# Router logits by 64-token halves, moved between the output transposes and the products with V

**Profile.** One profiled execution on the slowest core, in us unless ns is written; L12 is line 12 of the kernel. 1 busy time (PEld: TensorE's weight loads), 2 busy tenths in 40 slices (PEclk: granted clock), 3 DMA queues, 4 the chain that ended last, 5 costly groups with the idle time before them and its releaser, 6 DMA issues.

```text
span 1211.9 us, 22788 instructions
## 1 busy us (share of the span) xinstructions
PE 1073.6 (89%) x7073; PEld 950.2 (78%) x7073; DVE 908.9 (75%) x2658; ACT 464.1 (38%) x1137; POOL 434.2 (36%) x420
## 2 busy tenths in 40 slices
PE   5999999301799999999999999999999999999997
PEld 4777777301788888889888988888898889889886
DVE  5777666588688588768876886788588768868874
ACT  4767666101233433333333334332433333343333
POOL 2777000002322552344244325522542343255224
PEclk9999999755799999999999999999999999999999
DMA  5787554102201130122022111301220221113011
GB/s 124 200 213 209 130 125 109 29 0 69 80 18 36 44 113 0 55 67 69 0 78 79 35 35 43 105 9 35 70 87 0 78 79 35 35 43 109 4 44 60
DMA packets 135656, 83.53 MB, mean 69 GB/s; under 512 B 83920, under 2 KB 118736, under 8 KB 135568
## 3 DMA queue, kind: packets, MB, share of 16 engines
q1 hardware_dynamic: 128928, 60.86, 18.5%
q0 software_dynamic: 6640, 21.76, 5.9%
HBM read 70.02 MB, written 12.58 MB: 68 GB/s over the span
## 4 chain that ended last, share of the span: by engine, by line
PE 55%; DVE 18%; issue 6%; ACT 1%; DVEq 0%; POOLq 0%; POOL 0%; ACTq 0%
PE b_bank L1154 18%; PE b_bank L1156 17%; PE b_bank L1155 17%; DVE at_least L1014 4%; DVE onehot L1058 3%; DVE threshold L1013 2%; DVE counts L1016 2%; PE b_bank L1139 2%; PE b_bank L1149 1%; DVE small L999 1%; DVE key L1010 1%; DVE g L1108 1%; DVE key L1007 1%; DVE passed_i L1001 1%; DVE small L1000 1%
## 5 line engine op out<-in xcount | busy, mean ns | idle before, releaser
L876 POOL TENSOR_TENSOR hT_lo<-g,hT_hi 128x384 fp32r<-128x384 f32 x128 | 131.3, 1026 | 378.2 <-ACT hT_hi L931 378.0
L1154 PE MATMUL b_bank<-yT_hi,wi_hi 128*128 128x384 f32 x512 | 179.6, 351 | 0.0
L1156 PE MATMUL b_bank<-yT_hi,wi_lo 128*128 128x384 f32 x512 | 172.2, 336 | 0.0
L1155 PE MATMUL b_bank<-yT_lo,wi_hi 128*128 128x384 f32 x512 | 171.8, 335 | 0.0
L1154 PE MATMUL b_bank<-wo_hi,hT_hi 128*128 128x512 f32 x384 | 153.8, 400 | 0.0
L1156 PE MATMUL b_bank<-wo_hi,hT_lo 128*128 128x512 f32 x384 | 151.4, 394 | 0.0
L1155 PE MATMUL b_bank<-wo_lo,hT_hi 128*128 128x512 f32 x384 | 150.8, 393 | 0.0
L931 ACT ACTIVATE hT_hi<-g 128x384 fp32r<-128x384 f32 x128 | 67.3, 526 | 203.1 <-DVE g L1108 203.1
L1108 DVE SCALAR_TENSOR_TENSOR g<-neg,minus_slope,g 128x384 f32<-128x384 f32 x128 | 79.9, 624 | 68.5 <-ACT neg L928 68.0
L1014 DVE TENSOR_TENSOR at_least<-chosen_value,threshold 128x576 bf16<-128x576 f32 x146 | 115.2, 789 | 6.6 <-DVE threshold L1013 1.8
L927 ACT ACTIVATE g<-b_bank 128x384 f32<-128x384 f32 x128 | 62.2, 486 | 142.1 <-PE b_bank L1156 136.7
(11 more groups left out here) (163 smaller groups left out, 2419.0 us busy)
## 6 DMA issues: line engine op xcount, KB each, us to landing
w_stage<-in_moe_w_dram SPq DMA_DIRECT2D x134, 256.0 KB, 2.8
arena<-in_q_dram SPq DMA_DIRECT2D x24, 256.0 KB, 3.0
arena<-in_k_dram SPq DMA_DIRECT2D x24, 256.0 KB, 3.1
arena<-in_v_dram SPq DMA_DIRECT2D x24, 256.0 KB, 3.7
x_rows<-arena SPq DMA_DIRECT2D x24, 256.0 KB, 2.6
stage<-in_moe_w_in_dram POOLq DMA_DIRECT2D x16, 256.0 KB, 4.3
stage<-in_moe_w_out_dram POOLq DMA_DIRECT2D x16, 256.0 KB, 3.5
arena<-in_v_dram SPq DMA_DIRECT2D x16, 32.0 KB, 2.4
```

The costliest lines, as they stand in the source:

```text
L876: pool.tensor_tensor(hT[1][:, s % 3, :], g32[:, s % 2, :], hT[0][:, s % 3, :].bitcast(F32), ALU.subtract).then_inc(t_gr, 1)
L1154: pe.matmul(dst, stat[0], mov[0], start=first, stop=False)
L1155: pe.matmul(dst, stat[0], mov[1], start=False, stop=False)
L1156: return pe.matmul(dst, stat[1], mov[0], start=False, stop=last_)
```

**Old kernel.**

| what | value |
|---|---|
| time, median of 3 runs | 1210.52 us (1208.27 to 1215.03) |
| the profiled execution's own time | 1213.71 us |
| its span | 1211.9 us |
| TensorE matmuls, busy over the span | 1073.6 us (89%) |
| VectorE, busy over the span | 908.9 us (75%) |
| ScalarE, busy over the span | 464.1 us (38%) |
| from 150 to 180 us: TensorE / VectorE / ScalarE busy | 27.63 / 20.60 / 21.78 us |
| the same stretch, granted TensorE clock | 1.00 |

**Reference program.**

```python
def _attn_ref(q, k, v, n_global, n_local):       # 4 batches, 8 heads, 768 tokens, 64 per head
    scores = scale * np.matmul(q, k.transpose(0, 1, 3, 2))
    ...                                          # bias by distance; keep 8 globals and a window of 96
    a = np.exp(scores)
    a = a / (np.sum(a, axis=-1, keepdims=True) + 1e-09)
    return np.matmul(a, v).astype(np.float32)

def _moe_ref(x, w_gate, w1, w2):                 # x: 3072 x 512, 8 experts
    logits = x @ w_gate
    ...                                          # greedy assignment by logit, with a capacity
    # per expert: relu(x[mask] @ w1[e]) @ w2[e]

def _moe2_ref(x, w_in, w_out, alpha):
    h = x @ w_in
    g = np.maximum(h, 0.0) + alpha * np.minimum(h, 0.0)
    return (g @ w_out).astype(np.float32)
```

**Patch.** The logits of a tile are no longer four matmuls, each with 128 tokens as the stationary matrix, but eight, each with 64 tokens, which fill the lower or the upper 64 partitions of `psS[0]`. They stand behind the transposes of the output, just ahead of the products with V. The waits stay in their places; the signal `s_l` goes with the logits.

```diff
                             if g == 2:
                                 pe.wait_ge(s_const, 1)
-                            for c in range(DC):
-                                last = pe.matmul(psS[0][:, c * 2 * NE:(c + 1) * 2 * NE], OTs[:, c * P:(c + 1) * P], wgz[:, c, :],
-                                                 start=True, stop=True, skip_group_check=True)
-                            last.then_inc(s_l, 1)
                             pe.wait_ge(s_ke, min(g + 2, TT))
                             if g + 1 >= TT:
                                 pe.wait_ge(s_xn, g - 2)
                             transposed(psM, OTs).then_inc(s_ot, 1)
+                            for c in range(DC):
+                                for a in range(2):
+                                    last = pe.matmul(psS[0][a * D:(a + 1) * D, c * 2 * NE:(c + 1) * 2 * NE], OTs[:, c * P + a * D:c * P + (a + 1) * D], wgz[:, c, :],
+                                                     start=True, stop=True, skip_group_check=True)
+                            last.then_inc(s_l, 1)
                         if 1 <= g <= TT:
                             times_v(g - 1)
```

**Effect.** Slower: a run takes 1.2% more time than it did.

With the change the kernel took 1228.22 us (median of four runs, 1223.60 to 1230.29), beside 1212.78 us (1208.27 to 1218.51) for the kernel before: a ratio of 1.012 (the mean of the ratios run by run; the two medians divide to 1.0127), 95% interval 1.0065 to 1.0174. It is slower. Repeated later, beside runs of the kernel before with a median of 1219.81 us, the change came to 1.0090 (1.0073 to 1.0108); the two intervals overlap. Each ratio is taken against runs of the kernel before from the same session, so the ratios compare and the microseconds of different sessions don't.

What follows compares the result with a forecast made beforehand. The prediction took TensorE to bound the attention. Logits no longer covered by the wait for K's copy would add 21 x 0.9 = 19 us, giving 1229 us, between 1220 and 1234.

Steps and rivals of the forecast that it cites:

- the slip: Attention: products, next scores and VectorE's first read come later by the new logits' length; VectorE and ScalarE can't recover it.
- the length of the halves: New logits in the attention: sixteen 64-wide pieces take 0.99 us at most, taken as 0.9 us.
- The prediction's sum: Attention, 21 iterations that both copy a further K and emit logits: 21 x 0.9 = 19 us slower.
- lost cover: TensorE idles about 0.8 us before the output's transposes, logits come on top; this loss is the whole effect.
- the last iterations: Attention iterations without a K copy: claimed to stay as they are.
- The strongest other way: Attention logits: 16-column pieces run in pairs, about 0.25 us in all; 5 us exposed, 1215.5 us; within 0.5% given 0.05.

**Why the prediction was right, and where its sum was off.**

**The cause of the loss is the place.** In the old order the router logits stood between the transposes of K and those of the output. The output's transposes had to wait there in any case for VectorE's copy of K, so that the logits cost nothing. Behind the output's transposes they lie open on TensorE's path, in 21 iterations. Moved there in their old form (0.96 us a tile) they made the kernel 1.71% slower; in the new form (0.65 us) 0.90%, timed beside it, and 1.20% when the change was first timed. The new form in the old place cost nothing (ratio 0.9986). The halves' exposed length makes up 9.9 of the 14.7 us by which the attention grew, as worked out below. The loss grows with the length of what is exposed, which is what the prediction said.

**Right: nobody behind TensorE takes the slip back.** The prediction said that VectorE and ScalarE wait for TensorE there. After the change VectorE waited 0.80 us for the logits and still 1.13 us more for the next scores, and its first read of them slipped by 0.54 us an iteration, as they did; ScalarE stood idle for 2.24 us, in place of 1.71 before, until the products were there. The products of successive tiles went from 8.86 to 9.39 us apart.

**Off: the length of the halves.** The prediction took 0.9 us for the sixteen pieces, from the products with V, which take 62 ns a piece with the same 64-wide weights and 128 moving columns. With 16 moving columns the pieces took 0.65 us, and the products started 0.49 us after them: 31 ns a piece. So the price of the halves came out at about half: with the old logits kept in the old place as useless work, so that the change left no gap ahead of the halves, an iteration was 0.47 us longer than before. The prediction's sum was 21 x 0.9 = 19 us; the halves make 21 x 0.47 = 9.9 us.

It looks as if TensorE paid for a change of the array's shape (128 wide for the transposes, 64 wide for halves and products) once either way. In the kernel before, the weight loads of the products stand 0.17 us behind those of the output's transposes without any wait that the profile shows; in the kernel after, this 0.17 us stands ahead of the halves, and the products follow them without it. The Trainium skill (TensorEngine Tiling (Array Packing), Key Properties) says that a change of tiling mode drains TensorE. That the 0.17 us are this drain isn't shown: with the old 128-wide logits moved alone, the products' loads, again of another shape, stand only 0.03 us behind those of the logits, and K's transposes show 0.18 us behind loads of their own shape.

**Missed: the granted clock.** The prediction counted the gap only as lost cover. In the trace after, TensorE's clock fell to 0.50 in two places, 1.2 of 2.4 GHz, each time where a new batch begins: before the first fall it had stood idle for 0.66, 0.41 and 0.88 us within 4.3 us. In the kernel before, the first two of these gaps were there without the third, and the clock stayed at 1.00. By the starts of the products that followed, the two falls cost 0.6 + 2.0 + 1.6 = 4.2 us (9.81, 10.49 and 10.11 us in place of 9.18, 8.52 and 8.52). In a second trace of the same kernel there was one fall, which cost 2.7 us, and in the trace with the old logits moved alone, which has the same gap, there were three. With the gap filled by matmuls whose result is thrown away there was none. Over all, the clock fell at six of nine beginnings of a batch with the 0.88 us gap, and at none of nine without it. The Trainium skill (TensorE: Matmul & The Clock Gate, "What's actually happening") says that a monitor of how busy TensorE has been sets its clock; the filled gap agrees with that.

**The sum by the traces.** Besides the clock, the gap costs the difference between the change and the change with the gap filled: 9.39 - 9.33 = 0.06 us an iteration. 21 x (0.47 + 0.06) = 11.1 us, and 4.2 us of slow clock, less 2 x 0.38 us in the last iterations, which the prediction left as they were, but where the shorter halves save time because no K is copied (their products came 7.73 and 5.32 us apart, 8.11 and 5.70 before): 14.5 us. The attention of that trace ended 14.7 us later. That the predicted 1229 us lies so near the measured 1228.22 is thus partly luck: a term twice too big stood in for one that was missing, and the kernel before ran at 1212.78 us in that comparison, not at the 1210.52 us from which the prediction had added.

**The strongest other way didn't come.** The prediction's strongest rival had the pieces with 16 moving columns take 0.25 us in all, 5 us over the 21 iterations. They did run faster than those of the products, but at 0.47 us, and were exposed for 9.9 us.

**The wait that the profile shows is not the loss.** The new entry in TensorE's waits, 18.4 us for the copy of K, looks like the whole story and is larger than the loss. With the gap filled with useless work it vanished entirely, and the kernel was still 0.74% slower than before, where the change itself, timed beside it, cost 0.90%. The empty slot itself cost 0.06 us an iteration and what the clock lost (4.2 us in the trace after); the greater part of the loss is the work that used to stand in it and now stands somewhere else.

What stays open: how often the clock falls in an average execution and what decides at which batch it does (one fall cost 2.7 us in one trace of the change, two cost 4.2 us in the other); and why, after a gap of 0.88 us, the output's transposes start 0.10 us later behind those of K (1.51 us in place of 1.41), of which 0.06 us is left at the products, while after a gap of 0.21 us they start on time.

**What to carry to other kernels.**

Before an operation is moved on the busiest engine, look at what it stands in front of: if the next instruction waits for another engine anyway, and the operation is done before that wait ends, it is free where it is, and it costs its whole length anywhere else on that engine. Making it shorter there gains next to nothing (0.14% here), and the price of the move is its own step in the new place, not the idle time that appears in the old one. A new idle gap in a stretch that was nearly gapless can besides cost TensorE's clock, so the granted clock belongs among the first things to look at after a change of order.

**What was not expected of the hardware.**

Column-tiled pieces of 64 stationary and 16 moving columns in float32 went at 31 ns each, half of what the pieces of the same width with 128 moving columns take (62 ns), and the eight 128-wide pieces that they replace needed 0.96 us against their 0.65 us. Measured alike, from their start to that of the products behind them, it is 0.49 us for the sixteen halves and 0.89 us for the eight old pieces moved to the same place.

The granted clock fell to 0.50 for three to seven microseconds although in the iteration before each fall TensorE had not been idle for longer than 0.88 us at a stretch. Three gaps (about 0.67, 0.41 and 0.88 us) within 4.3 us stood before each fall; but the same three gaps passed without a fall at three of nine places, and without the 0.88 us gap it never fell there.
